# Bonus of the second round on TensorE, earlier state work in rounds 0 and 1, and low parts on VectorE

**Profiler page.** One profiled execution on the slowest core, in us unless ns is written; L12 is line 12 of the kernel. 1 busy time (PEld: TensorE's weight loads), 2 busy tenths in 40 slices (PEclk: granted clock), 3 DMA queues, 4 the chain that ended last, 5 costly groups with the idle time before them and its releaser, 6 DMA issues.

```text
span 852.2 us, 19091 instructions
## 1 busy us (share of the span) xinstructions
PE 839.2 (98%) x8235; PEld 670.2 (79%) x8235; DVE 498.5 (58%) x633; ACT 343.5 (40%) x678; POOL 111.5 (13%) x86
## 2 busy tenths in 40 slices
PE   9989999999999999999999999999999999999998
PEld 5556778778778777788888888888888888888886
DVE  7868879789798888881354533433433433433332
ACT  2546454453552452552344433333323333333222
POOL 1110323423413323321000000000000000000000
PEclk9989999999999999999999999999999999999999
DMA  9934315045034043103002001001001001000001
GB/s 330 344 80 118 73 49 120 27 94 118 25 98 97 26 118 83 39 27 148 39 1 111 1 1 38 1 0 38 1 1 37 1 1 37 0 0 37 0 0 38
DMA packets 12270, 51.02 MB, mean 60 GB/s; under 512 B 1856, under 2 KB 1984, under 8 KB 10464
## 3 DMA queue, kind: packets, MB, share of 16 engines
q1 hardware_dynamic: 11904, 48.83, 19.7%
q10 hardware_dynamic: 288, 1.05, 0.3%
HBM read 45.16 MB, written 4.72 MB: 59 GB/s over the span
## 4 chain that ended last, share of the span: by engine, by line
PE 83%; DVE 12%; issue 2%; DMA 1%; ACT 1%; DVEq 0%; ACTq 0%
PE bank L948 23%; PE bank L734 19%; PE bank L970 11%; PE bank L747 9%; PE HB L970 8%; DVE X L538 5%; PE PT L970 4%; PE HB L310 2%; PE HB L331 2%; PE bank L821 1%; DVE T L542 1%; DVE XR L622 1%; DMA X<-in_rkT 1%; PE HB L320 1%; PE HB L365 1%
## 5 line engine op out<-in xcount | busy, mean ns | idle before, releaser
L1151 DVE SCALAR_TENSOR_TENSOR graw<-gt,bank 128x512 f32<-128x512 f32 x95 | 65.3, 688 | 169.3 <-ACT gt L1058 169.3
L1058 ACT ACTIVATE gt<-bank 128x512 f32<-128x512 f32 x95 | 56.8, 598 | 179.3 <-PE bank L948 179.3
L734 PE MATMUL bank<-xh,w12h 128*128 128x512 f32 x288 | 114.8, 399 | 0.3 <-DVE ab L774 0.3
L734 PE MATMUL bank<-xh,w12l 128*128 128x512 f32 x288 | 114.3, 397 | 0.0
L734 PE MATMUL bank<-xl,w12h 128*128 128x512 f32 x288 | 113.8, 395 | 0.0
L948 PE MATMUL bank<-zh,wih 128*128 128x512 f32 x288 | 112.0, 389 | 0.0
L948 PE MATMUL bank<-zl,wih 128*128 128x512 f32 x288 | 112.0, 389 | 0.0
L948 PE MATMUL bank<-zh,wil 128*128 128x512 f32 x288 | 112.0, 389 | 0.0
L1153 DVE TENSOR_TENSOR gl<-graw,gh 128x512 fp32r<-128x512 f32 x95 | 65.8, 692 | 66.4 <-ACT gh L1062 66.4
L1062 ACT ACTIVATE gh<-graw 128x512 fp32r<-128x512 f32 x95 | 60.0, 632 | 72.0 <-DVE graw L1151 72.0
L538 DVE TENSOR_TENSOR X<-X,T 128x1024 f32<-128x1024 f32 x60 | 83.6, 1394 | 2.9 <-ACT XR L432 0.5
(11 more groups left out here) (139 smaller groups left out, 1476.5 us busy)
## 6 DMA issues: line engine op xcount, KB each, us to landing
nrk<-in_rk SPq DMA_DIRECT2D x11, 768.0 KB, 7.5
X<-in_rkT SPq DMA_DIRECT2D x20, 384.0 KB, 7.2
nv<-in_vp SPq DMA_DIRECT2D x12, 512.0 KB, 4.1
out_y<-osb SPq DMA_DIRECT2D x18, 256.0 KB, 2.1
W<-in_wT SPq DMA_DIRECT2D x22, 192.0 KB, 3.5
w<-in_w3T SPq DMA_DIRECT2D x8, 512.0 KB, 9.4
w12raw<-in_w SPq DMA_DIRECT2D x3, 1024.0 KB, 14.8
wiraw<-in_w_in SPq DMA_DIRECT2D x1, 3072.0 KB, 11.0
```

Of the source, the lines that this page charges most:

```text
L734: last = nc.tensor.matmul((pa if kind == "a" else pb)[:, :], lhs, (xh, xl, xh)[part][par][:, kk, :], start=(i == 0), stop=(i == UP // 2 - 1))
L1058: nc.scalar.activation(gt[:], hb[f % 2][:, :], ACT.Relu, bias=3.0).then_inc(act_t, 1)
L1151: nc.vector.scalar_tensor_tensor(graw[:], gt[:], 6.0, hb[f % 2][:, :], ALU.min, ALU.mult).then_inc(dve_g, 1)
```

**Old kernel.**

| what | value |
|---|---|
| median of 3 runs | 852.73 us (852.4 to 853.07) |
| the profiled execution's own time; its span | 853.95 us; 852.2 us |
| TensorE busy | 839.2 us (98%) |
| VectorE, ScalarE, GpSimd busy | 498.5, 343.5, 111.5 us |
| 0 to 20 us: TensorE busy | 18.57 us |
| 20 to 40 us: TensorE busy | 18.67 us |
| 40 to 60 us: TensorE busy; mean granted clock | 15.73 us; 0.83 |
| 120 to 140 us: TensorE, VectorE busy | 20.00, 19.42 us |
| 420 to 852 us: TensorE busy | 428.06 us of 432 |

**Reference program.**

```python
for t in range(S):
    cur = np.einsum('bhd,bhe->bhde', u[None] * kt, vt)
    y[:, :, t] = np.einsum('bhd,bhde->bhe', rt, state + cur)
    state = wt[:, :, :, None] * state + np.einsum('bhd,bhe->bhde', kt, vt)
```

```python
a = x @ w1                      # 384 -> 1024
b = x @ w2
h = a * b @ w3                  # 1024 -> 1024
x = h @ w_out                   # 1024 -> 384
h = x @ w_in                    # 384 -> 2048
g = h * np.clip(h + 3.0, 0.0, 6.0) / 6.0
out = g @ w_out2                # 2048 -> 384
```

**Modification.**

- The bonus coefficients of round 1 come from TensorE, as those of round 0 did: VectorE multiplies r and k into a tile RK of its own, TensorE multiplies it with u, and ScalarE copies the result. GpSimd's two products and VectorE's reduction begin with round 2, and the rows of r and k for round 1 are not loaded.
- In rounds 0 and 1 the new state and the block products (with their guards against zero) stand in slot 5, and the new state doesn't wait for y.
- In rounds 0 and 1 ScalarE makes the first four of 16 diagonals in slot 0, and the other 12 in slot 1.
- The order of the fold pieces is changed, and round 1 has 18 of them behind it, not 20.
- VectorE, not GpSimd, makes all low parts of a*b.
- GpSimd's first product of the bonus for round 2 stands in slot 2 of round 1.

```diff
+FOLD[8:24] = FOLD[8:13] + FOLD[16:22] + FOLD[13:16] + FOLD[22:24]
-FOLD_BEHIND = ((2, 2, 2, 2, 1, 2, 2, 3, 2), (3, 2, 2, 2, 1, 2, 2, 3, 3))
+FOLD_BEHIND = ((2, 2, 2, 2, 1, 2, 2, 3, 2), (3, 1, 2, 2, 1, 2, 2, 3, 2))
...
+    RK = room("RK", [P, Q, T], FP32)
...
+    EAGER = 4
...
-            if n == 0:
-                pe_first_coef(pe)
+            if n < NG:
+                pe_first_coef(pe, n)
...
-                                    Dg[:, 2 * q:2 * q + 2, :].rearrange("p a t -> p (a t)"), ud[:, q % PAIRS, :],
+                                    RK[:, q, :], ud[:, q % PAIRS, :],
...
-            if n == 0:
-                act_first_coef(act)
+            if n < NG:
+                act_first_coef(act, n)
+                diagonals(act, n, range(0, EAGER))
         elif slot == 1:
             copies(act, n, 2)
-            diagonals(act, n, 0)
+            diagonals(act, n, range(EAGER, 2 * Q) if n < NG else range(0, Q))
         elif slot == 2:
-            diagonals(act, n, 1)
+            if n >= NG:
+                diagonals(act, n, range(Q, 2 * Q))
...
         def new_state():
-            e.wait_ge(pe_Y, n + 1)
+            if n >= NG:
+                e.wait_ge(pe_Y, n + 1)
...
+        def products_of_r_and_k(m):
+            e.wait_ge(x_in[m], 16)
+            if m:
+                e.wait_ge(pe_coef, m)
+            nc.vector.tensor_tensor(RK[:], X[m][:, 0], X[m][:, 1], ALU.mult).then_inc(dve_rk, 1)
...
         elif slot == 5 and n < NG:
             left_of_first_state()
+            new_state()
+            block_products()
...
-            if n < KEPT:
+            if NG <= n < KEPT:
                 new_state()
-            if ahead and n <= NG:
+            if n == NG:
                 block_products()
         elif slot == 8 and ahead:
+            if n + 1 < NG:
+                products_of_r_and_k(n + 1)
             first_updates(n + 1)
             first_scores(n + 1)
-            bonus(n + 1)
+            if n + 1 >= NG:
+                bonus(n + 1)
...
+        elif slot == 2 and n + 1 == NG:
+            e.wait_ge(pe_L, 2 * n + 2)
+            bonus_r_u(n + 1)
-        elif slot == 5 and n + 1 < ROUNDS:
+        elif slot == 5 and NG <= n + 1 < ROUNDS:
             e.wait_ge(dve_t4, n + 2)
+            if n + 1 > NG:
+                bonus_r_u(n + 1)
             bonus_terms(n + 1)
...
-    def pool_ab_lo(e, m, f):
+    def dve_ab_lo(e, m, f):
+
         e.wait_ge(act_hi, KF * m + f + 1)
         at = (KF * m + f) % BUFS
-        nc.gpsimd.tensor_tensor(abl[:, at, :], ab[:], abh[:, at, :].bitcast(FP32), ALU.subtract).then_inc(pool_lo, 1)
...
-        load_rk(sync, 1)
...
                 dve_round(dve, ln, n, n % NG, slot, n // NG % 2)
+                for m, f in ends(*slot_before(n, slot), "b") if n >= NG else []:
+                    dve_ab_lo(dve, m, f)
```

More of the change, by code:

```diff
@@ L250, in program @@
     pool_link = sem("pool_link")
-    pool_ruk, pool_lo, pool_dec = (
-        sem("pool_" + x) for x in ("ruk", "lo", "dec"))
+    pool_ruk, pool_dec = (sem("pool_" + x) for x in ("ruk", "dec"))
     HEAD = ((0, D), (HALF, HALF + D))
@@ L290, in load_rk @@
     def load_rk(e, n):
-        if n > 1:
-            e.wait_ge(dve_coef, n - 1)
+        if n > NG:
+            e.wait_ge(dve_coef, n - NG)
         e.dma_start(nrk[:].rearrange("t a o b c -> t a (o b c)"), rk[n]).then_inc(rk_in, 16)
@@ L438, in square, with pe_first_coef, act_first_coef, diagonals @@
         nc.scalar.activation(SQ[:], W[:], ACT.Square).then_inc(act_sq, 1)
-    def pe_first_coef(pe):
-        pe.wait_ge(dve_rk, 1)
-        pe.wait_ge(ud_in, 16)
+    def pe_first_coef(pe, n):
+        pe.wait_ge(dve_rk, n + 1)
+        if n == 0:
+            pe.wait_ge(ud_in, 16)
+        else:
+            pe.wait_ge(act_coef, n)
         for q in range(Q):
             last = nc.tensor.matmul(pb[:, 0:2 * Q].rearrange("t (o q) -> t q o", q=Q)[:, q, :],
-                                    Dg[:, 2 * q:2 * q + 2, :].rearrange("p a t -> p (a t)"), ud[:, q % PAIRS, :],
+                                    RK[:, q, :], ud[:, q % PAIRS, :],
                                     start=True, stop=True)
         last.then_inc(pe_coef, 1)
-    def act_first_coef(act):
-        act.wait_ge(pe_coef, 1)
+    def act_first_coef(act, n):
+        act.wait_ge(pe_coef, n + 1)
         nc.scalar.activation(coef[:], pb[:, 0:2 * Q], ACT.Copy).then_inc(act_coef, 1)
-    def diagonals(act, n, o):
+    def diagonals(act, n, columns):
         if n == 0:
             act.wait_ge(setup_pool, 1)
-        if n:
-            act.wait_ge(dve_coef, n)
+        else:
             act.wait_ge(dve_dg, n)
-        else:
-            act.wait_ge(act_coef, 1)
-        for j in range(o * Q, (o + 1) * Q):
+        act.wait_ge(*((act_coef, n + 1) if n < NG else (dve_coef, n - 1)))
+        for j in columns:
             last = nc.scalar.activation(Dg[:, j, :], diag[:], ACT.Copy, scale=coef[:, j:j + 1])
@@ L613, in first_updates @@
         def first_updates(m):
-            e.wait_ge(*((x_in[m % 2], 16 + 32 * (m // 2)) if m else (dve_rk, 1)))
+            e.wait_ge(*((x_in[m % 2], 16 + 32 * (m // 2)) if m >= NG else (dve_rk, m + 1)))
             ln.wait()
@@ L630, in bonus @@
         def bonus(m):
-            e.wait_ge(pool_ruk, m)
+            e.wait_ge(pool_ruk, m - 1)
             e.wait_ge(act_dg, 2 * m)
@@ L645, in dve_round @@
             block_products()
-            first_products_of_r_and_k()
+            products_of_r_and_k(n)
             first_updates(n)
@@ L684, in dve_round, with bonus_r_u, bonus_terms @@
                 x_lo(1, HB[:, 0])
-            if n < KEPT:
+            if NG <= n < KEPT:
                 new_state()
-            if ahead and n <= NG:
+            if n == NG:
                 block_products()
         elif slot == 8 and ahead:
+            if n + 1 < NG:
+                products_of_r_and_k(n + 1)
             first_updates(n + 1)
             first_scores(n + 1)
-            bonus(n + 1)
+            if n + 1 >= NG:
+                bonus(n + 1)
     def pool_round(e, lp, n, g, slot):
-        def bonus_terms(m):
-            e.wait_ge(rk_in, 16 * m)
+        def bonus_r_u(m):
+            e.wait_ge(rk_in, 16 * (m - 1))
             ruk = nrk[:, 0]
             lp.inc(nc.gpsimd.tensor_tensor(ruk, ruk, ub[:].unsqueeze(2).to_broadcast([P, 2, GB, PAIRS * D]), ALU.mult))
+        def bonus_terms(m):
             lp.wait()
-            ruk = ruk.rearrange("t o b c -> t (o b c)")
+            ruk = nrk[:, 0].rearrange("t o b c -> t (o b c)")
             nc.gpsimd.tensor_tensor(ruk, nrk[:, 1].rearrange("t o b c -> t (o b c)"), ruk, ALU.mult).then_inc(pool_ruk, 1)
@@ L740, in pe_ff1 @@
                 if i == 0:
-                    pe.wait_ge(*((dve_lo, f + 1) if m == LAST else (pool_lo, KF * m + f + 1)))
+                    pe.wait_ge(dve_lo, KF * m + f + 1)
                     pe.wait_ge(act_hi, KF * m + f + 1)
@@ L772, in dve_ab_mult @@
             e.wait_ge(act_hi, KF * m + f)
-            e.wait_ge(*((dve_lo, f) if m == LAST and f else (pool_lo, KF * m + f)))
+            e.wait_ge(dve_lo, KF * m + f)
         nc.vector.tensor_tensor(ab[:], pb[:, :], a_sb[:], ALU.mult).then_inc(dve_ab, 1)
@@ L780, in act_ab_hi @@
         nc.scalar.activation(abh[:, (KF * m + f) % BUFS, :], ab[:], ACT.Copy).then_inc(act_hi, 1)
-    def pool_ab_lo(e, m, f):
+    def dve_ab_lo(e, m, f):
         e.wait_ge(act_hi, KF * m + f + 1)
         at = (KF * m + f) % BUFS
-        nc.gpsimd.tensor_tensor(abl[:, at, :], ab[:], abh[:, at, :].bitcast(FP32), ALU.subtract).then_inc(pool_lo, 1)
-    def dve_ab_lo(e, f):
-        e.wait_ge(act_hi, KF * LAST + f + 1)
-        at = (KF * LAST + f) % BUFS
         nc.vector.tensor_tensor(abl[:, at, :], ab[:], abh[:, at, :].bitcast(FP32), ALU.subtract).then_inc(dve_lo, 1)
@@ L1130, in wo_lo @@
                                     ALU.subtract).then_inc(dve_wo, 1)
+        for m, f in ends(ROUNDS - 1, SLOTS - 1, "b"):
+            dve_ab_lo(dve, m, f)
         for f in range(KF):
             dve_ab_mult(dve, LAST, f)
-            dve_ab_lo(dve, f)
+            dve_ab_lo(dve, LAST, f)
             for q in wi_parts(f):
@@ L1220, in _ @@
             for slot in range(SLOTS):
-                for m, f in ends(*slot_before(n, slot), "b") if n >= NG else []:
-                    pool_ab_lo(pool, m, f)
                 pool_round(pool, lp, n, n % NG, slot)
-        for m, f in ends(ROUNDS - 1, SLOTS - 1, "b"):
-            pool_ab_lo(pool, m, f)
     stack.close()
```

**Effect.** The edit hardly moved the run time (+0.25%).

| | before | changed |
|---|---|---|
| median | 852.73 us | 855.84 us |
| ratio to before, 95% interval | 1 | 1.0025 [1.0013, 1.0037] |
| profiled execution: time, span | 853.95, 852.2 us | 856.27, 854.5 us |

The changed kernel is slower by about a quarter of a per cent. The page of its profiled execution (busy us, share of the span, instructions) shows TensorE 2.4 us busier, VectorE 5.4 us busier (498.5 before) and GpSimd at less than half; the passes over X on VectorE now take 1224 ns each, where they took 1394 ns (the last of these lines is of before). The 40 low parts of the earlier trace rows are no longer GpSimd's.

A forecast was written before the change was run, and what follows sets the result against it. TensorE, busy for 98% of the span, was taken to bound the kernel. The terms 0.9 + 1.8 + 1.5 + 1.0 - 1.0 = 4.2 us gave 848.5 us, range 845.5 to 851.8.

The forecast's parts named there:

- The wait for the second XR of round 1 (1.8 us) closes.: Round 1: TensorE's 1.8 us wait for the second XR nearly closes, counted as 1.8 us gained.
- The 2.0 us for which TensorE stands in the middle of these block products: TensorE's 2.0 us of issue idle in the middle of a block product, counted half, as 1.0 us gained.
- The wait for the keys in round 0 (0.9 us) closes.: Round 0: early diagonals take ScalarE work from in front of the keys, which can give back 0.9 us.
- The clock stays up without the idle time, 1.5 us.: Four fold pieces after the idle time took 2.93 us; without the gap TensorE should keep its clock, worth about 1.5 us.
- The eight coefficient products, estimated at 1 us.: Eight small coefficient products on TensorE fill the hole of the second XR wait; estimated at 1 us, subtracted as 1.0.
- The new state no longer waits for y, and the second XR of round 1 comes 2 us earlier.: Into round 1: VectorE's 1.44 us wait for y goes; second XR about 2 us earlier, counting the 0.9.
- The low parts on VectorE cost nothing on the path.: 40 instructions move from GpSimd, 28 us more on VectorE; mostly regained where GpSimd holds it up, zero on the path.
- The named way to the other side, a late VectorE in rounds 2 to 11: Fuller VectorE delivers XR and ab late; if a quarter reaches TensorE, about 855.5 us; chance of slower overall 0.11.

**Why the prediction was wrong.**

The forecast was 848.5 us, 4.2 us faster; the kernel takes 855.84 us, 1.0025 times the time before. The main cause is that TensorE's own instructions arrive late in round 1. In the second block products it stands at one place of its list until a 16 KB packet of its instruction queue has come, and that packet waits while the DMA engines carry loads, those of round 2 among them, which the end of round 0's y has just let start. In one execution of the changed kernel TensorE came to these block products 0.31 us earlier than before and left for the keys behind them 1.04 us later. With the loads of r and k for round 2 held until these block products are done, the packet starts at 43.67 us instead of 49.76, the stop of 3.59 us is gone, and the changed kernel takes 0.9993 times the time before, where unheld on the same chip it takes 1.0037: 3.8 us. The same hold gives the kernel before only 1.0 us (0.9988). So with the instructions on time the change is neutral within what these intervals can tell; the late instructions are what makes it slower. The clock of TensorE has a part in the 3.8 us: with the loads held, the seven executions with a mean granted clock of 0.999 or more took 851.18 to 852.27 us, the five at 0.996 or 0.997 took 853.88 to 855.66 us. How large that part is stays open.

Point by point:

- **The wait for the second XR of round 1 (1.8 us) closes.** It did, and gained nothing. It lay ahead of the stop, and the stop ends when the instructions come, not when XR does: 1.77 + 1.96 = 3.73 us of waiting before, 3.59 us after. This is the step that failed. A wait that precedes another wait on the same engine is worth nothing by itself where the second one ends at a time of its own. Nor was there much to win without the stop: with the loads of round 2 held in both kernels, 1.77 us of waiting for XR in the one stand against 1.95 us of coefficient products in the other.
- **The 2.0 us for which TensorE stands in the middle of these block products, with no releaser shown ("issue"), were counted as half gone.** They grew to 3.6 us. Nothing in the change shortens them, and the trace of before showed what they were: the DMA engines at 88% in the two microseconds around them and the transfers ending as TensorE went on. They should have been followed to the transfers.
- **The wait for the keys in round 0 (0.9 us) closes.** It did too, and ran into a stop of the same kind: the issue waits in y grew from 0.7 to 1.5 us. That these are late instructions too is read from the traces (the packet before the stop ends at 31.26 us before and at 32.01 us after, and TensorE goes on 1.3 and 1.5 us later); no run took this stop away, and with the loads of r and k for round 2 held it was still 1.3 us.
- **The clock stays up without the idle time, 1.5 us.** The idle time stayed, and the four fold pieces behind it took 2.93 us again, at a granted clock of 0.50 (1.2 GHz). With both loads of r and k for round 2 held back, the stop was gone, the profiled execution stayed at 1.00 (2.4 GHz) there, and the four took 1.56 us. With the load of the rows of r and k alone held, the stop was gone too, but in the profiled execution the clock had fallen to 0.50 by then.
- **The eight coefficient products, estimated at 1 us.** They take 1.95 us, which the same products of round 0 show in the trace of before (1.95 us for 16 instructions); a row was there and an estimate was used. Beside the stop it didn't matter for the time: with round 1's bonus made as before the kernel is as slow, 1.0031.
- **The new state no longer waits for y, and the second XR of round 1 comes 2 us earlier.** VectorE is done with it at 47.40 us instead of 47.91, half a microsecond earlier (1.3 us, counted from the end of the first 18 products of each execution). The first block products of round 1 also need a copy of X that ScalarE makes behind its work on y. They wait 0.53 us for ScalarE now, where they waited 0.54 us for VectorE, and VectorE too waits 1.32 us for that copy.
- **The low parts on VectorE cost nothing on the path.** This was right. VectorE got only 5.4 us busier, though 28 us of work came: its 60 passes over X went from 1394 to 1224 ns once GpSimd was quiet. With the low parts back on GpSimd these passes took 1395 ns again and the kernel 1.0048 times the time before. Three short waits of TensorE for XR behind round 1, 1.2 us together, went with the move and came back with it undone. TensorE's waits for ab grew from 0.3 to 1.1 us; they stayed with the move undone (1.3 us), and what made them grow is open. The named way to the other side, a late VectorE in rounds 2 to 11, was the wrong one.

What made the packet later in the changed kernel than before (49.76 against 47.96 us, 1.8 us) is only partly shown. For 1.07 us of it TensorE comes later to the first block products of round 1 (42.51 against 41.44 us); 0.8 us of that is the start of the profiled execution, where the first 18 products, which the change doesn't touch, took 8.57 us and not 7.76. The other 0.73 us is a longer time from there to the packet, 7.25 us against 6.52; another execution of the changed kernel shows 7.21 us. The load of the rows of r and k for round 2 no longer waits for VectorE's reduction and joins the transfers 3 us earlier; with it held back the time to the packet is 6.24 us. But with round 1's bonus made as before, where this load comes later, it is 7.28 us, so the cause of these 0.73 us stays open.

On instructions, the Trainium skill ("Runtime: NRT & Kernel Launch", section "Instruction fetch mechanics") says that an engine's sequencer fetches them ahead in blocks of 16 KiB over a DMA queue, and that the cost of crossing into a new block is "mostly hidden". This trace agrees on the block (packets of 16384 bytes). It doesn't agree on the cost here: 3.59 us stood open behind a burst of loads, and with 1.5 MB of these held back the stop was gone.

**What to carry to other kernels.**

An idle time that the profile calls "issue", in the middle of a run of equal products, may be the engine waiting for its own instructions: look at the DMA share around it, and at what was loaded just then. Before a wait is counted as a gain, look for the next wait of the same engine and ask what ends it; if that is an event that the change doesn't bring forward, the gain is zero. Where a burst of loads is not needed soon, it can be held until the engine with the longest instruction list has passed its next stop. That costs one wait in the code; here it took 3.8 us from the changed kernel and 1.0 us from the one before, and some of the idle time came back once the held loads ran.

**What the hardware showed unexpectedly.**

The granted clock of TensorE doesn't follow from idle time alone. With only the rows of r and k for round 2 held back in the changed kernel it fell between 44 and 46 us to 0.50 (1.2 GHz), with TensorE busy for 2.00 of 2.00 us, while products with two columns ran; with X held too, the same products ran behind the same idle time of 0.53 us and it stayed at 1.00 (2.4 GHz). In the kernel before with both loads held, a wait of 1.77 us passed without a fall. What decides it, these runs don't show. The same kernel differs by it from one execution to the next: with only the rows held, five executions at a mean of 1.00 took 851.56 to 853.08 us, and five at 0.993 to 0.998 took 854.17 to 856.04 us.

TensorE's stop doesn't end with the late packet of instructions: in each run with the stop it went on only 1.29 to 1.56 us after the packet's end.

With 57 us of work taken off GpSimd, VectorE got back 10.2 us in the passes over X alone (83.6 to 73.4 us for the 60); with that work back on GpSimd they took 83.7 us.
